# Attention and two feed-forward stages on one core: GpSimd rounds the weight combinations itself, two of them use one stage, and queries' loads stand ahead of quads' weights in the queue of transfers

## The chip, the core and the metric

The kernel runs on one core of a Trainium2 chip. The metric is device time in microseconds of one execution (lower is better). The engines are TensorE (PE in the rows; PEld are its weight loads), VectorE (DVE), ScalarE (ACT), GpSimd (POOL) and SyncE (SP), whose queue issues nearly all transfers. Each engine runs its own list of instructions in order, and semaphores tie the lists together.

## What is computed

All data is float32. There are 4608 tokens (8 batches of 576), with 512 features.

```python
x = attention(q, k, v)              # 8 heads of 64, softmax inside chunks of 64 tokens
xn = (x - mean(x)) / sqrt(var(x) + 1e-6) * g_ln
x = x + max(xn @ w_ch1, 0) @ w_ch2  # 512 -> 2048 -> 512
h = max(x @ w_in, 0)                # 512 -> 1024
conv = sum of 3 taps of h along the sequence, per feature
out = (h * sigmoid(conv)) @ w_out   # 1024 -> 512
```

## The kernel before

**Splitting.** A float32 operand is kept as two parts, `hi` (rounded to the type float32r) and `lo` (the rest), and a product takes three matmuls: hi·hi, hi·lo, lo·hi (lines 596 to 598 and 748 to 750, tiles whose names end in h and l).

**Chunks.** The tokens are worked in nine chunks of 512 (0 to 8). While the feed-forward stage of chunk j runs, the attention of chunk j+1 is slipped in, in four groups of 128 tokens; group (c, g) is group g of chunk c. `values_and_scores(c, g)` on TensorE multiplies group g's probabilities with its values (line 644) and, interleaved, forms the next group's scores (line 610), so it waits for the next group's queries and keys to land. Two slots of `qv_sb` and `k_sb` hold the groups; `load_group` on SP refills a slot once the values of the group in it are done (semaphore `value_done`). VectorE makes the probabilities of a group (lines 1212 to 1234), TensorE turns them (line 634).

**Chunks 0 and 1** use the weights `w1` and `w2` as they are: for each of 16 tiles f of hidden features, `up` (12 matmuls) and, two tiles later, `down` (12 matmuls). In chunk 1 the attention of chunk 2 is done at f = 3, 5, 7, 9; the last of these is `values_and_scores(2, 3)`, which also needs group (3, 0). After tile 11 come the sums for the normalisation of chunk 2; after tile 13 VectorE inverts (line 1326) and scales (line 1333), after tile 14 it makes differences of blocks (line 1347), after tile 15 it splits the first block (line 1351).

**Chunks 2 to 8** multiply by `w1` with seven products of half-sized blocks in place of eight (`quad`, eight quads a chunk, `product` at lines 748 to 750). That needs four combinations of blocks of `w1` beside three plain blocks. All seven, split, lie in a scratch tensor in HBM, `wq_scratch`, from which `load_quad` fetches 1792 KB per quad into one of three slots. The slots lie over the SBUF of `w1`, whose tiles come free as chunk 1 passes them.

**The combinations** are made once, during chunk 1, for q = 0 to 7:

1. SP: `load_stage(q)` brings two tiles of `w1` to `stage_raw` (lines 458, 459).
2. GpSimd: four additions or subtractions of 128x256 (lines 568 to 573) fill `s_raw`.
3. ScalarE: `cast_combos(q)` rounds the four to `s_hi` (line 981). It stands in ScalarE's own list in hidden tile f = q + 6 of chunk 1 (`COMBOS_AT`).
4. GpSimd: `s_lo` = `s_raw` - `s_hi` (line 575, written over `s_raw`).
5. SP: `store_combos(q)` writes both to `wq_scratch` (lines 464, 465).

There are two stages (sets of these buffers), used in turn: q % 2. Stage 0 lies over tiles that chunk 1 has done with after four hidden tiles, stage 1 after six (`STAGE_TILES`). GpSimd starts a combination in a used stage when its store has landed (`combos_out`). SP's list is one queue: a wait in it holds everything behind it. Before a quad may start, TensorE waits for its weights; the first block of chunk 2, taken by ScalarE (`take_block`, line 1016) and VectorE (line 1351), waits for all combinations to have landed, as `th`, `tl` and `wq` lie over the stages.

**In the quads** SP issues `load_quad(n)` when quad n-3 is done (`p3_done`), and after the quads 1 to 4 a `load_group`.

The last part (w_in, the taps and w_out, for eight batches) follows chunk 8 and is not touched.

Of the kernel before, what the change touches and what calls it, by code (L numbers as in the profile page):

```python
# [35 lines left out]
NC = T // NT  # L36
GP = GC // 2
# [14 lines left out]
RSTD_AT = 1  # L52
SUM_AT, MEAN_AT, SQSUM_AT, VAR_AT, SCALE_AT, BLOCK_AT = 9, 10, 11, 12, 13, 14
QUADS = 8
NEXT_GROUPS = {2: 0, 4: 1}
COMBOS_AT = {f: f - 6 for f in range(6, 14)}
BLOCK_QUADS = {1: 0, 2: 1, 3: 2, 4: 3}
MEAN_QUAD, VAR_QUAD = 5, 6
SEVEN = 7
# [17 lines left out]
def build(nc, qv, kk, g_ln, w1, w2, w_in, conv_w, w_out, out):  # L77
# [6 lines left out]
    def at(name, shape, dt, offset):  # L84
        return nc.alloc_sbuf_tensor_at(name, [P, *shape], dt, offset=offset)
# [26 lines left out]
    SLOTS = 2  # L112
# [45 lines left out]
    STAGES, STAGE_TILES = 2, (4, 6)  # L158
# [5 lines left out]
    s_raw = [at(f"s_raw{i}", [4, 2 * P], F32, sums_at[i]) for i in range(STAGES)]  # L164
    s_lo = [at(f"s_lo{i}", [4, 2 * P], F32R, sums_at[i]) for i in range(STAGES)]
    s_hi = [at(f"s_hi{i}", [4, 2 * P], F32R, sums_hi_at[i]) for i in range(STAGES)]

    def slot_of_quad(n):
        return (n + 1) % WSLOTS
# [80 lines left out]
    def hidden_before(j, half=None):  # L250
        return half * FT if half is not None else (j + 1) * FT
# [146 lines left out]
    with block:  # L398
# [3 lines left out]
        def _(sp):  # L402
# [49 lines left out]
                sp.dma_start(wq_dram[:, :, 1, s_at, :], w1l[:, tiles, cols].bitcast(F32)).then_inc(plain_out, 16)  # L452

            def load_stage(q):
                i, use = q % STAGES, q // STAGES
                if use:
                    sp.wait_ge(s_all, 2 * (q - STAGES) + 2)
                sp.dma_start(stage_raw[i][:, 0, :], w1[:, q, :]).then_inc(stage_in[i], 16)
                sp.dma_start(stage_raw[i][:, 1, :], w1[:, q + QUADS, :]).then_inc(stage_in[i], 16)

            def store_combos(q):
                i, use = q % STAGES, q // STAGES
                sp.wait_ge(combos_made[i], use + 1)
                sp.dma_start(wq_dram[:, q, 0, SEVEN - 4:SEVEN, :], s_hi[i][:, :, :].bitcast(F32)).then_inc(combos_out[i], 16)
                sp.dma_start(wq_dram[:, q, 1, SEVEN - 4:SEVEN, :], s_lo[i][:, :, :].bitcast(F32)).then_inc(combos_out[i], 16)
# [7 lines left out]
            sp.wait_ge(plain_out, 6 * 16)  # L473
            sp.wait_ge(ffn1_done, hidden_before(1) + STAGE_TILES[0])
            load_stage(0)
            load_group(2, 3)
            sp.wait_ge(ffn1_done, hidden_before(1) + STAGE_TILES[1])
            load_stage(1)
            store_combos(0)
            load_stage(2)  # L480
            for q in range(1, QUADS):
                if q in NEXT_GROUPS:
                    load_group(3, NEXT_GROUPS[q])
                store_combos(q)
                if q + 2 < QUADS:
                    load_stage(q + 2)
            sp.wait_ge(ffn1_done, hidden_before(1) + 2 * SEVEN)
            load_quad(0)
            for i in range(STAGES):
                sp.wait_ge(combos_out[i], 32 * (QUADS // STAGES))  # L490
            sp.wait_ge(ffn1_done, hidden_before(2))
            load_quad(1)
            load_quad(2)
            for n in range(WSLOTS, ALL_QUADS):
                c, q = FIRST_QUADS + (n - WSLOTS) // QUADS, (n - WSLOTS) % QUADS
                if c + 1 < NC and q - 1 in BLOCK_QUADS:
                    after_next = (c + 1) * GP + BLOCK_QUADS[q - 1] + SLOTS
                    if after_next < NG:
                        load_group(after_next // GP, after_next % GP)
                load_quad(n)  # L500
                if n == WO_LOAD:
                    sp.wait_ge(block_lo, SEVEN * CHUNKS_BY_QUADS)
                    sp.dma_start(stage_wo_raw[:, :, :], w_out.rearrange("(f p) n -> p f n", p=P)).then_inc(wo_raw_in, 16)
                if n in WO_STORES:
                    upto = WO_STORES[n]
                    tiles = slice(upto - GT // 2, upto)
                    sp.wait_ge(wo_split, upto)
                    sp.dma_start(wo_dram[:, 0, tiles, :], stage_wo_hi[:, tiles, :].bitcast(F32)).then_inc(wo_out, 16)
                    sp.dma_start(wo_dram[:, 1, tiles, :], stage_wo_lo[:, tiles, :].bitcast(F32)).then_inc(wo_out, 16)
                    if upto == GT:  # L510
                        sp.wait_ge(wo_out, 4 * 16)
                        sp.dma_start(wi_raw[:, :, :], w_in.rearrange("(k p) n -> p k n", p=P)).then_inc(weights_in[-1], 16)
# [32 lines left out]
        def _(pool):  # L545
# [12 lines left out]
            for p in SPLITS[SPLIT_EARLY:]:  # L558
                split_lo(pool, p)
            for q in range(QUADS):  # L560
                i, use = q % STAGES, q // STAGES
                pool.wait_ge(stage_in[i], 32 * (use + 1))
                if use:
                    pool.wait_ge(combos_out[i], 32 * use)
                first, second = stage_raw[i][:, 0, :], stage_raw[i][:, 1, :]
                a11, a12, a21, a22 = first[:, 0:2 * P], first[:, 2 * P:], second[:, 0:2 * P], second[:, 2 * P:]
                sums = s_raw[i]
                nc.gpsimd.tensor_tensor(sums[:, 0, :], a21, a22, ALU.add).then_inc(s_one, 1)
                nc.gpsimd.tensor_tensor(sums[:, 2, :], a11, a21, ALU.subtract).then_inc(s_all, 1)
                pool.wait_ge(s_one, q + 1)  # L570
                nc.gpsimd.tensor_tensor(sums[:, 1, :], sums[:, 0, :], a11, ALU.subtract).then_inc(s_two, 1)
                pool.wait_ge(s_two, q + 1)
                nc.gpsimd.tensor_tensor(sums[:, 3, :], a12, sums[:, 1, :], ALU.subtract).then_inc(s_all, 1)
                pool.wait_ge(s_cast, q + 1)
                nc.gpsimd.tensor_tensor(s_lo[i][:, :, :], sums[:, :, :], s_hi[i][:, :, :].bitcast(F32),
                                        ALU.subtract).then_inc(combos_made[i], 1)
# [347 lines left out]
        def _(act):  # L924
# [48 lines left out]
                cols = summed(c, n)  # L973
                nc.scalar.copy(ln_hi[:, cols], ln_sum[:, cols]).then_inc(lnh_done, 1)

            def cast_combos(q):
                i, use = q % STAGES, q // STAGES
                act.wait_ge(s_all, 2 * q + 2)
                if use:
                    act.wait_ge(combos_out[i], 32 * use)  # L980
                nc.scalar.copy(s_hi[i][:, :, :], s_raw[i][:, :, :]).then_inc(s_cast, 1)

            def chunk(j, attend, score_next=False):
                for f in range(FT):
                    if attend and f in VALUE_AT and (score_next or VALUE_AT[f] + 1 < GP):
# [3 lines left out]
                        store_x2(j - 1)  # L989
                    if attend and f in TURN_AT:  # L990
                        take_turned(j + 1, TURN_AT[f])
                    if f in COMBOS_AT:
                        cast_combos(COMBOS_AT[f])
                    if attend:
                        if f == SUM_AT:
                            hi_of_sum(j + 1, 1)
# [7 lines left out]
            def take_block(c, i):  # L1004
                m = c - FIRST_QUADS
                if m == 0:
                    act.wait_ge(ffn1_done, hidden_before(FIRST_QUADS))
                    for stage in range(STAGES):
                        act.wait_ge(combos_out[stage], 32 * (QUADS // STAGES))
                else:  # L1010
                    act.wait_ge((p1_done, p6_done, p7_done, p2_done, p2_done, p4_done, p3_done)[i], QUADS * m)
                if xn_blocks[i][0] in ("T1", "T2", "T3", "T4"):
# [601 lines left out]
```

## Time and profile before

| What | Value |
|---|---|
| Time, three runs | 1286.8, 1288.85, 1289.98 us; median 1288.85 |
| Profiled execution | 1285.96 us, of which the span of its records is 1284.2 us |
| TensorE busy (matmuls) | 1261.6 us, 98% of the span |
| VectorE, ScalarE, GpSimd busy | 61%, 36%, 9% |
| Mean granted clock of TensorE | 0.996 of full |
| Transfers | 200.6 MB, 156 GB/s over the span |

Times in rows are microseconds from the start of the span, durations in the groups by line nanoseconds. An idle time in square brackets is followed by what ended it. "issue" as its end means that the profile shows no releaser; it can be a semaphore of a transfer as well as the engine's own issuing.

### The profile page before, as it was taken

What the parts mean: (1) busy time and instruction counts of PE and PEld (TensorE: products, weight loads), DVE (VectorE), ACT (ScalarE), POOL (GpSimd) and SP (SyncE); (2) the same over time, 40 slices, a digit from 0 to 9 for tenths busy, and PEclk for the clock granted to TensorE, in tenths of its full rate; (3) what the DMA queues carried; (4) which work ended last, traced back from release to release, by engine and by line L of the source; (5) the groups of instructions that cost most, each with busy time, mean ns of one, the idle gap of its engine ahead of it and who ended that gap; (6) DMA issues with size and microseconds to landing.
All of it is one profiled execution on the core that took longest, in us unless ns stands there. A gap on an engine that the chain in (4) does not pass through costs nothing.

```text
span 1284.2 us, 23828 instructions
## 1 busy us (share of the span) xinstructions
PE 1261.6 (98%) x9762; PEld 1137.1 (89%) x9762; DVE 789.4 (61%) x1364; ACT 464.9 (36%) x930; POOL 119.1 (9%) x121
## 2 busy tenths in 40 slices
PE   7999989899999999999999999999999999999998
PEld 7999877788888888888888888999998999999987
DVE  6666657657667667567567557336865666756661
ACT  4733224334334334334334333225633333323330
POOL 3900066000000000000000000440000000000000
PEclk9999999899999999999999999999999999999999
DMA  9126346755654564554654645855120110101001
GB/s 353 61 73 222 116 177 251 287 205 196 230 191 187 214 231 187 192 228 173 234 205 166 240 172 207 310 217 202 37 71 17 62 69 17 61 32 45 33 17 58
DMA packets 48941, 200.58 MB, mean 156 GB/s; under 512 B 4049, under 2 KB 10193, under 8 KB 40401
## 3 DMA queue, kind: packets, MB, share of 16 engines
q1 hardware_dynamic: 44096, 189.82, 39.2%
q10 hardware_dynamic: 4752, 9.44, 1.9%
q8 instruction: 69, 1.13, 0.4%
q14 instruction: 24, 0.19, 0.0%
HBM read 161.50 MB, written 37.75 MB: 155 GB/s over the span
## 4 chain that ended last, share of the span: by engine, by line
PE 97%; DMA 1%; DVE 1%; issue 1%; ACT 0%; SPq 0%; ACTq 0%
PE ps L596 24%; PE ps L597 23%; PE ps L598 23%; PE ps L748 8%; PE ps L750 7%; PE ps L749 7%; PE ps L644 3%; PE ps L634 1%; PE ps L610 1%; DMA wq<-wq_scratch 1%; PE ps L677 0%; PE ps L676 0%; DMA k_sb<-in_kk 0%; DVE row_sum L1224 0%; PE ps L683 0%
## 5 line engine op out<-in xcount | busy, mean ns | idle before, releaser
L596 PE MATMUL ps<-hh,w2h 128*128 128x512 f32 (+1 forms) x528 | 196.5, 372 | 0.0
L597 PE MATMUL ps<-hl,w2h 128*128 128x512 f32 (+1 forms) x528 | 194.3, 368 | 0.0
L598 PE MATMUL ps<-hh,w2l 128*128 128x512 f32 (+1 forms) x528 | 192.6, 365 | 0.0
L748 PE MATMUL ps<-xnh,wq 128*128 128x256 f32 x448 | 126.6, 283 | 5.1 <-DMA wq<-wq_scratch 5.1
L1388 DVE TENSOR_TENSOR sum_sb<-ps,snap_sb 128x256 f32<-128x256 f32 x56 | 23.8, 424 | 169.4 <-PE ps L750 169.4
L749 PE MATMUL ps<-xnl,wq 128*128 128x256 f32 x448 | 127.0, 283 | 0.0
L750 PE MATMUL ps<-xnh,wq 128*128 128x256 f32 x448 | 126.9, 283 | 0.0
L598 PEld LDWEIGHTS ps<-hh,w2l 128*128 128x128 f32 x528 | 100.0, 189 | 17.1
L1150 ACT ACTIVATE h_pad<-ps 128x576 f32<-128x576 f32 x64 | 41.7, 652 | 198.9 <-PE ps L598 198.8
L597 PE MATMUL ps<-wol,gh 128*128 128x512 f32 x288 | 112.4, 390 | 0.0
L598 PE MATMUL ps<-woh,gl 128*128 128x512 f32 x288 | 112.4, 390 | 0.0
L596 PE MATMUL ps<-woh,gh 128*128 128x512 f32 x288 | 112.2, 389 | 0.0
L596 PEld LDWEIGHTS ps<-hh,w2h 128*128 128x128 f32 x528 | 100.7, 191 | 11.2
L597 PEld LDWEIGHTS ps<-hl,w2h 128*128 128x128 f32 x528 | 100.7, 191 | 9.5
L1534 DVE SCALAR_TENSOR_TENSOR conv<-h_pad,cw_sb,conv 128x576 f32<-128x576 f32 x128 | 104.5, 817 | 5.6 <-ACT conv L1156 5.5
L1528 DVE TENSOR_SCALAR conv<-h_pad,cw_sb 128x576 f32<-128x576 f32 x56 | 29.1, 520 | 118.9 <-ACT h_pad L1150 118.9
L748 PE MATMUL ps<-th,wq 128*128 128x256 f32 x336 | 98.1, 292 | 0.5 <-ACT snap_sb L1031 0.5
L750 PE MATMUL ps<-th,wq 128*128 128x256 f32 x336 | 95.2, 283 | 0.0
L749 PE MATMUL ps<-tl,wq 128*128 128x256 f32 x336 | 95.1, 283 | 0.0
L748 PEld LDWEIGHTS ps<-xnh,wq 128*128 128x128 f32 x448 | 85.8, 191 | 10.4 <-DMA wq<-wq_scratch 5.5
L749 PEld LDWEIGHTS ps<-xnl,wq 128*128 128x128 f32 x448 | 85.8, 192 | 4.4
L750 PEld LDWEIGHTS ps<-xnh,wq 128*128 128x128 f32 x448 | 85.8, 192 | 0.0
(147 smaller groups left out, 3096.8 us busy)
## 6 DMA issues: line engine op xcount, KB each, us to landing
wq<-wq_scratch SPq DMA_DIRECT2D x56, 1792.0 KB, 6.7
qv_sb<-in_qv SPq DMA_DIRECT2D x34, 512.0 KB, 7.5
y_raw<-x_scratch SPq DMA_DIRECT2D x8, 1152.0 KB, 5.6
out<-o_sb SPq DMA_DIRECT2D x36, 256.0 KB, 2.0
k_sb<-in_kk SPq DMA_DIRECT2D x34, 256.0 KB, 7.7
w_raw<-in_w SPq DMA_DIRECT2D x8, 1024.0 KB, 11.0
x_scratch<-x_cur ACTq DMA_DIRECT2D x5, 1024.0 KB, 6.1
stage_raw<-in_w SPq DMA_DIRECT2D x16, 256.0 KB, 4.2
```

Of the source, the lines that this page charges most:

```text
L596: nc.tensor.matmul(o, wh, xh, start=first, stop=False)
L597: nc.tensor.matmul(o, wh, xl, start=False, stop=False)
L598: return nc.tensor.matmul(o, wl, xh, start=False, stop=last)
L610: mm = nc.tensor.matmul(ps_score(c, gl_)[h, to], qv_of[h, cols], k_of[h, cols], start=True, stop=True)
L644: mm = nc.tensor.matmul(ps_val(c, gl_)[e, to], qv_of[u, (8 + p) * QC:(9 + p) * QC], probT[u, p * QC:(p + 1) * QC], start=True, stop=True)
L748: nc.tensor.matmul(o, wh, xh, start=start and k == 0, stop=False, skip_group_check=True)
L749: nc.tensor.matmul(o, wh, xl, start=False, stop=False, skip_group_check=True)
L750: mm = nc.tensor.matmul(o, wl, xh, start=False, stop=k == 1, skip_group_check=True)
L1150: nc.scalar.activation(h_pad[:, f % GSLOTS, 1:S + 1].rearrange("p (s n) -> p s n", s=2), ps_gate(f), ACT.Relu).then_inc(relu_done, 1)
L1388: nc.vector.tensor_tensor(sum_22, ps_five, snap_v, ALU.add).then_inc(two_added, 1)
L1528: nc.vector.tensor_scalar(c, h, cw_sb[:, f, 0:1], None, ALU.mult).then_inc(tap0_done, 1)
L1534: nc.vector.scalar_tensor_tensor(c, h, cw_sb[:, f, t:t + 1], c, ALU.mult, ALU.add).then_inc(tap_done, 1)
```

## The change

GpSimd does the rounding of step 3 itself, directly after the sums, and ScalarE no longer has it in its list. The combinations 0 and 1 both use stage 0, the even ones from 2 on use stage 1, the odd ones stage 0 (`stage_of`). SP's list changes in four places: `load_stage(1)` moves ahead of the load of group (2, 3); `load_stage(2)` ahead of the first store; the load of group (3, 0) from ahead of the third store to ahead of the second; and the first `load_quad` from behind the last store to ahead of it. In the quads each `load_group` stands ahead of the `load_quad` that follows the same quad, where it stood behind it.

```diff
--- before.py
+++ after.py
@@ -52,8 +52,7 @@
 RSTD_AT = 1
 SUM_AT, MEAN_AT, SQSUM_AT, VAR_AT, SCALE_AT, BLOCK_AT = 9, 10, 11, 12, 13, 14
 QUADS = 8
-NEXT_GROUPS = {2: 0, 4: 1}
-COMBOS_AT = {f: f - 6 for f in range(6, 14)}
+NEXT_GROUPS = {1: 0, 4: 1}
 BLOCK_QUADS = {1: 0, 2: 1, 3: 2, 4: 3}
 MEAN_QUAD, VAR_QUAD = 5, 6
 SEVEN = 7
@@ -164,6 +163,11 @@
     s_raw = [at(f"s_raw{i}", [4, 2 * P], F32, sums_at[i]) for i in range(STAGES)]
     s_lo = [at(f"s_lo{i}", [4, 2 * P], F32R, sums_at[i]) for i in range(STAGES)]
     s_hi = [at(f"s_hi{i}", [4, 2 * P], F32R, sums_hi_at[i]) for i in range(STAGES)]
+
+    def stage_of(q):
+        return (0, 0) if q == 0 else (0, (q + 1) // 2) if q % 2 else (1, q // 2 - 1)
+
+    STAGE_USES = (QUADS // 2 + 1, QUADS // 2 - 1)
 
     def slot_of_quad(n):
         return (n + 1) % WSLOTS
@@ -452,14 +456,14 @@
                 sp.dma_start(wq_dram[:, :, 1, s_at, :], w1l[:, tiles, cols].bitcast(F32)).then_inc(plain_out, 16)
 
             def load_stage(q):
-                i, use = q % STAGES, q // STAGES
+                i, use = stage_of(q)
                 if use:
-                    sp.wait_ge(s_all, 2 * (q - STAGES) + 2)
+                    sp.wait_ge(s_all, 2 * (q - STAGES if q > 1 else 0) + 2)
                 sp.dma_start(stage_raw[i][:, 0, :], w1[:, q, :]).then_inc(stage_in[i], 16)
                 sp.dma_start(stage_raw[i][:, 1, :], w1[:, q + QUADS, :]).then_inc(stage_in[i], 16)
 
             def store_combos(q):
-                i, use = q % STAGES, q // STAGES
+                i, use = stage_of(q)
                 sp.wait_ge(combos_made[i], use + 1)
                 sp.dma_start(wq_dram[:, q, 0, SEVEN - 4:SEVEN, :], s_hi[i][:, :, :].bitcast(F32)).then_inc(combos_out[i], 16)
                 sp.dma_start(wq_dram[:, q, 1, SEVEN - 4:SEVEN, :], s_lo[i][:, :, :].bitcast(F32)).then_inc(combos_out[i], 16)
@@ -473,28 +477,28 @@
             sp.wait_ge(plain_out, 6 * 16)
             sp.wait_ge(ffn1_done, hidden_before(1) + STAGE_TILES[0])
             load_stage(0)
+            load_stage(1)
             load_group(2, 3)
             sp.wait_ge(ffn1_done, hidden_before(1) + STAGE_TILES[1])
-            load_stage(1)
-            store_combos(0)
             load_stage(2)
-            for q in range(1, QUADS):
+            for q in range(QUADS):
                 if q in NEXT_GROUPS:
                     load_group(3, NEXT_GROUPS[q])
+                if q == QUADS - 1:
+                    sp.wait_ge(ffn1_done, hidden_before(1) + 2 * SEVEN)
+                    load_quad(0)
                 store_combos(q)
-                if q + 2 < QUADS:
+                if 3 <= q + 2 < QUADS:
                     load_stage(q + 2)
-            sp.wait_ge(ffn1_done, hidden_before(1) + 2 * SEVEN)
-            load_quad(0)
             for i in range(STAGES):
-                sp.wait_ge(combos_out[i], 32 * (QUADS // STAGES))
+                sp.wait_ge(combos_out[i], 32 * STAGE_USES[i])
             sp.wait_ge(ffn1_done, hidden_before(2))
             load_quad(1)
             load_quad(2)
             for n in range(WSLOTS, ALL_QUADS):
                 c, q = FIRST_QUADS + (n - WSLOTS) // QUADS, (n - WSLOTS) % QUADS
-                if c + 1 < NC and q - 1 in BLOCK_QUADS:
-                    after_next = (c + 1) * GP + BLOCK_QUADS[q - 1] + SLOTS
+                if c + 1 < NC and q in BLOCK_QUADS:
+                    after_next = (c + 1) * GP + BLOCK_QUADS[q] + SLOTS
                     if after_next < NG:
                         load_group(after_next // GP, after_next % GP)
                 load_quad(n)
@@ -558,7 +562,7 @@
             for p in SPLITS[SPLIT_EARLY:]:
                 split_lo(pool, p)
             for q in range(QUADS):
-                i, use = q % STAGES, q // STAGES
+                i, use = stage_of(q)
                 pool.wait_ge(stage_in[i], 32 * (use + 1))
                 if use:
                     pool.wait_ge(combos_out[i], 32 * use)
@@ -571,6 +575,8 @@
                 nc.gpsimd.tensor_tensor(sums[:, 1, :], sums[:, 0, :], a11, ALU.subtract).then_inc(s_two, 1)
                 pool.wait_ge(s_two, q + 1)
                 nc.gpsimd.tensor_tensor(sums[:, 3, :], a12, sums[:, 1, :], ALU.subtract).then_inc(s_all, 1)
+                pool.wait_ge(s_all, 2 * q + 2)
+                nc.gpsimd.tensor_copy(s_hi[i][:, :, :], sums[:, :, :]).then_inc(s_cast, 1)
                 pool.wait_ge(s_cast, q + 1)
                 nc.gpsimd.tensor_tensor(s_lo[i][:, :, :], sums[:, :, :], s_hi[i][:, :, :].bitcast(F32),
                                         ALU.subtract).then_inc(combos_made[i], 1)
@@ -973,13 +979,6 @@
                 cols = summed(c, n)
                 nc.scalar.copy(ln_hi[:, cols], ln_sum[:, cols]).then_inc(lnh_done, 1)
 
-            def cast_combos(q):
-                i, use = q % STAGES, q // STAGES
-                act.wait_ge(s_all, 2 * q + 2)
-                if use:
-                    act.wait_ge(combos_out[i], 32 * use)
-                nc.scalar.copy(s_hi[i][:, :, :], s_raw[i][:, :, :]).then_inc(s_cast, 1)
-
             def chunk(j, attend, score_next=False):
                 for f in range(FT):
                     if attend and f in VALUE_AT and (score_next or VALUE_AT[f] + 1 < GP):
@@ -989,8 +988,6 @@
                         store_x2(j - 1)
                     if attend and f in TURN_AT:
                         take_turned(j + 1, TURN_AT[f])
-                    if f in COMBOS_AT:
-                        cast_combos(COMBOS_AT[f])
                     if attend:
                         if f == SUM_AT:
                             hi_of_sum(j + 1, 1)
@@ -1006,7 +1003,7 @@
                 if m == 0:
                     act.wait_ge(ffn1_done, hidden_before(FIRST_QUADS))
                     for stage in range(STAGES):
-                        act.wait_ge(combos_out[stage], 32 * (QUADS // STAGES))
+                        act.wait_ge(combos_out[stage], 32 * STAGE_USES[stage])
                 else:
                     act.wait_ge((p1_done, p6_done, p7_done, p2_done, p2_done, p4_done, p3_done)[i], QUADS * m)
                 if xn_blocks[i][0] in ("T1", "T2", "T3", "T4"):
```

Lines of the changed kernel are four higher in this part. On SP, from the first store of a combination, the list of before reads as follows (`stage_raw_92`, `s_hi_98`, `s_lo_96` are stage 0, `_93`, `_99`, `_97` stage 1; `qv_sb` and `k_sb` are a group's load, here that of (3, 0)):

```order
L464 DMA wq_scratch<-s_hi_98 128x1024 [waits combos_made0]
L465 DMA wq_scratch<-s_lo_96 128x1024
L458 DMA stage_raw_92<-in_w 128x512 [waits s_all]
L459 DMA stage_raw_92<-in_w 128x512
L464 DMA wq_scratch<-s_hi_99 128x1024 [waits combos_made1]
L465 DMA wq_scratch<-s_lo_97 128x1024
L458 DMA stage_raw_93<-in_w 128x512 [waits s_all]
L459 DMA stage_raw_93<-in_w 128x512
L409 DMA qv_sb<-in_qv 128x1024 [waits value_done]
L410 DMA k_sb<-in_kk 128x512
L464 DMA wq_scratch<-s_hi_98 128x1024 [waits combos_made0]
L465 DMA wq_scratch<-s_lo_96 128x1024
```

In the changed kernel SP's list from the first `load_stage` is this; the two group loads are those of (2, 3) and (3, 0):

```order
L462 DMA stage_raw_92<-in_w 128x512 [waits ffn1_done,plain_out]
L463 DMA stage_raw_92<-in_w 128x512
L462 DMA stage_raw_92<-in_w 128x512 [waits s_all]
L463 DMA stage_raw_92<-in_w 128x512
L413 DMA qv_sb<-in_qv 128x1024 [waits value_done]
L414 DMA k_sb<-in_kk 128x512
L462 DMA stage_raw_93<-in_w 128x512 [waits ffn1_done]
L463 DMA stage_raw_93<-in_w 128x512
L468 DMA wq_scratch<-s_hi_98 128x1024 [waits combos_made0]
L469 DMA wq_scratch<-s_lo_96 128x1024
L413 DMA qv_sb<-in_qv 128x1024 [waits value_done]
L414 DMA k_sb<-in_kk 128x512
```

The load of group (3, 0) now has one store ahead of it and waits for `value_done` alone; before it stood behind two stores, each waiting for a combination.

SP at the end of the combinations and into the quads (`wq_84`, `wq_85`, `wq_83` are the three slots of quads' weights), before:

```order
L464 DMA wq_scratch<-s_hi_98 128x1024 [waits combos_made0]
L465 DMA wq_scratch<-s_lo_96 128x1024
L464 DMA wq_scratch<-s_hi_99 128x1024 [waits combos_made1]
L465 DMA wq_scratch<-s_lo_97 128x1024
L470 DMA wq_84<-wq_scratch 128x3584 [waits ffn1_done]
L470 DMA wq_85<-wq_scratch 128x3584 [waits ffn1_done,combos_out1,combos_out0]
L470 DMA wq_83<-wq_scratch 128x3584
L470 DMA wq_84<-wq_scratch 128x3584 [waits p3_done]
L470 DMA wq_85<-wq_scratch 128x3584 [waits p3_done]
L409 DMA qv_sb<-in_qv 128x1024 [waits value_done]
L410 DMA k_sb<-in_kk 128x512
L470 DMA wq_83<-wq_scratch 128x3584 [waits p3_done]
```

and now:

```order
L468 DMA wq_scratch<-s_hi_99 128x1024 [waits combos_made1]
L469 DMA wq_scratch<-s_lo_97 128x1024
L474 DMA wq_84<-wq_scratch 128x3584 [waits ffn1_done]
L468 DMA wq_scratch<-s_hi_98 128x1024 [waits combos_made0]
L469 DMA wq_scratch<-s_lo_96 128x1024
L474 DMA wq_85<-wq_scratch 128x3584 [waits ffn1_done,combos_out1,combos_out0]
L474 DMA wq_83<-wq_scratch 128x3584
L474 DMA wq_84<-wq_scratch 128x3584 [waits p3_done]
L413 DMA qv_sb<-in_qv 128x1024 [waits value_done]
L414 DMA k_sb<-in_kk 128x512
L474 DMA wq_85<-wq_scratch 128x3584 [waits p3_done]
L413 DMA qv_sb<-in_qv 128x1024 [waits value_done]
```

The first load of a slot moved ahead of the last store, and each group's load moved one slot load up.

On GpSimd, from the third sum of combination 0, before:

```order
L571 TENSOR_TENSOR s_raw_94<-s_raw_94,stage_raw_92 128x256 [waits s_one]
L573 TENSOR_TENSOR s_raw_94<-stage_raw_92,s_raw_94 128x256 [waits s_two]
L575 TENSOR_TENSOR s_lo_96<-s_raw_94,s_hi_98 128x1024 [waits s_cast]
L568 TENSOR_TENSOR s_raw_95<-stage_raw_93 128x256 [waits stage_in1]
L569 TENSOR_TENSOR s_raw_95<-stage_raw_93 128x256
L571 TENSOR_TENSOR s_raw_95<-s_raw_95,stage_raw_93 128x256 [waits s_one]
```

and now:

```order
L575 TENSOR_TENSOR s_raw_94<-s_raw_94,stage_raw_92 128x256 [waits s_one]
L577 TENSOR_TENSOR s_raw_94<-stage_raw_92,s_raw_94 128x256 [waits s_two]
L579 CAST s_hi_98<-s_raw_94 128x1024 [waits s_all]
L581 TENSOR_TENSOR s_lo_96<-s_raw_94,s_hi_98 128x1024 [waits s_cast]
L572 TENSOR_TENSOR s_raw_94<-stage_raw_92 128x256 [waits combos_out0,stage_in0]
L573 TENSOR_TENSOR s_raw_94<-stage_raw_92 128x256
```

The cast stands in GpSimd's list in place of a wait for ScalarE's, and combination 1 takes stage 0, for which it waits until the store of combination 0 has landed.

## Rows read from the trace of the kernel before

**Rows 1.** The page's busy times and shares of the span.
```profile
PE 1261.6 (98%) x9762; PEld 1137.1 (89%) x9762; DVE 789.4 (61%) x1364; ACT 464.9 (36%) x930; POOL 119.1 (9%) x121
```

**Rows 2.** Waits of TensorE: us in total, times, longest.
```profile
PE ps L748 <- DMA wq<-wq_scratch: 5.1, 1, 5.1
PE ps L644 <- issue: 4.5, 3, 3.3
PE ps L634 <- DVE prob L1234: 1.2, 2, 0.6
```

**Rows 3.** Stretches: length, busy (count) per engine, granted clock, DMA share, GB/s.
```profile
178.39:181.73 3.34, 0.00 (x1) 0.03 (x1) 0.00 (x0) 0.00 (x0) 3.34 (x3) 1.00 0.83 332
182.82:186.56 3.74, 3.74 (x15) 2.96 (x10) 3.03 (x4) 0.51 (x1) 0.55 (x1) 0.54 0.76 257
143.00:223.70 80.70, 76.70 (x511) 62.26 (x509) 47.06 (x59) 24.78 (x36) 44.39 (x40) 0.98 0.53 193
223.70:228.79 5.09, 0.00 (x0) 0.00 (x1) 3.58 (x6) 1.66 (x3) 0.00 (x0) 0.88 0.97 397
228.79:234.28 5.49, 5.49 (x19) 4.91 (x20) 1.29 (x2) 1.41 (x3) 0.00 (x0) 0.50 1.01 431
```

**Rows 4.** Timeline of SP: start, us, line, transfer issued.
```profile
156.22 0.33 SPq L458 DMA_DIRECT2D stage_raw<-in_w  x1
...
176.48 0.46 SPq L409 DMA_DIRECT2D qv_sb<-in_qv  x1
...
220.52 4.24 SPq L470 DMA_DIRECT2D wq<-wq_scratch  x3
...
438.01 0.43 SPq L409 DMA_DIRECT2D qv_sb<-in_qv  x1
...
450.38 0.33 SPq L470 DMA_DIRECT2D wq<-wq_scratch  x1
```

**Rows 5.** VectorE takes the values of group (2, 2).
```profile
165.97 0.69 DVE L1244 COPY x_cur<-ps 128x512 f32<-128x512 f32 x1 [2.98 <-PE ps L644]
```

**Rows 6.** The chain that ended last, near the 447th microsecond.
```profile
446.51 0.38 issue
```

**Rows 7.** Timeline of GpSimd in chunk 1, with idle time before.
```profile
149.41 0.74 POOL L573 TENSOR_TENSOR s_raw<-stage_raw,s_raw 128x256 f32<-128x256 f32 x1
163.77 2.38 POOL L575 TENSOR_TENSOR s_lo<-s_raw,s_hi 128x1024 fp32r<-128x1024 f32 x1 [13.61 <-ACT s_hi L981]
...
217.08 2.58 POOL L575 TENSOR_TENSOR s_lo<-s_raw,s_hi 128x1024 fp32r<-128x1024 f32 x1 [1.16 <-ACT s_hi L981]
```

**Rows 8.** Lines of GpSimd by shape: busy us, mean ns, idle before.
```profile
L575 POOL TENSOR_TENSOR s_lo<-s_raw,s_hi 128x1024 fp32r<-128x1024 f32 x8 | 19.3, 2417 | 27.3 <-ACT s_hi L981 27.3
L579 POOL CAST stage_wo_hi<-stage_wo_raw 128x512 fp32r<-128x512 f32 x8 | 5.3, 660 | 582.4 <-DMA stage_wo_raw<-in_w_out 582.4
```

**Rows 9.** Landing of the stores of `s_lo`, from issue.
```profile
DMA to landing us min/median/max: 3.5/3.9/5.6
```

**Rows 10.** Landing of the loads of `k_sb`, from issue.
```profile
DMA to landing us min/median/max: 3.5/7.7/8.9
```

**Rows 11.** TensorE's last `up` matmul of tile 13 in chunk 1.
```profile
209.71 0.39 PE L598 MATMUL ps<-xnh,w1l 128*128 128x512 f32 x1
```

**Rows 12.** ScalarE takes the first block of chunk 2.
```profile
223.97 0.62 ACT L1016 CAST xnh<-xc 128x512 fp32r<-128x512 f32 x1 [2.37 <-DMA wq_scratch<-s_lo]
```

**Rows 13.** VectorE inverts and scales in chunk 1.
```profile
213.26 3.35 DVE L1326 RECIPROCAL ln_sum<-ln_sum 128x256 f32<-128x256 f32 x2
216.65 4.88 DVE L1333 SCALAR_TENSOR_TENSOR xc<-xc,g_sb,ln_sum 128x512 f32<-128x512 f32 x4
```

**Rows 14.** VectorE's scaling in a later chunk, with GpSimd idle.
```profile
314.48 2.73 DVE L1333 SCALAR_TENSOR_TENSOR xc<-xc,g_sb,ln_sum 128x512 f32<-128x512 f32 x4
```

**Rows 15.** VectorE's small addition beside GpSimd's subtraction.
```profile
171.61 2.08 DVE L1224 TENSOR_SCALAR row_sum<-row_sum 128x8 f32<-128x8 f32 x1
```

**Rows 16.** All of that addition: ns min/median/max, first and last start.
```profile
L1224 DVE TENSOR_SCALAR row_sum<-row_sum x36: 171/172/2092, 9.8 to 744.1; 128x8 f32<-128x8 f32 x36
```

## Prediction

> **What bounds the kernel now.** I read the page's busy times first: TensorE has matmuls under way for 98% of the span [rows 1], no other engine comes near. So only what TensorE waits for, and what lowers its clock, can be won. The list of its waits is short [rows 2]: 5.1 us once for quads' weights, 4.5 us in three times on line 644 with the releaser "issue", 1.2 us for turned probabilities. The stretches put a price on the two long ones [rows 3]. At 178.39 TensorE stands for 3.34 us, and the 3.74 us of matmuls behind it run at a granted clock of 0.54. At 223.70 it stands for 5.09 us, and the next 5.49 us run at 0.50, the level of 1.2 GHz. At 1.00 (2.4 GHz) these matmuls would need 0.54 x 3.74 and 0.50 x 5.49 us, so the low clock costs 1.72 and 2.75 us. The two places together cost 12.9 us.
>
> What ends each wait: the first is `values_and_scores(2, 3)`, which needs the group (3, 0). SP's timeline has no group load between the combinations' stores until 176.48 [rows 4], and TensorE goes on 5.2 us after it. The slot was free at 165.97, when VectorE took the values that release it [rows 5]; for 10 us SP was held behind combinations. The second is the transfer of `wq`, issued at 220.52 behind the last store [rows 4]. A small third: at 446.51 the chain has 0.38 us of "issue" again [rows 6], 8.5 us after a group load at 438.01 [rows 4]; with its like it is 4.5 - 3.34 = 1.1 us [rows 2, 3].
>
> **The change part by part.**
>
> *Rounding on GpSimd.* Combination 0 had its sums ready at 149.41 + 0.74 = 150.15, and GpSimd then stood 13.61 us for ScalarE's cast [rows 7], which stands at a later hidden tile in ScalarE's list. Now the cast follows at once. The trace has no 128x1024 cast on GpSimd. Below: 1.05 to 1.3 us, from a 128x512 one (mean 660 ns [rows 8]) at 1.6 to 2 times that. Above: 2.42 us, the subtraction of the same shape [rows 8]. I take 1.2 us, since operation and types are those of the lower row. The handing over to ScalarE and back took 1.16 us [rows 7], so a combination takes as long as before: GpSimd was busy 44.39 us for eight [rows 3], 5.55 each, and with 1.2 us this is 6.75 us.
>
> *When the combinations are done.* Combination 0 is ready at 150.15 + 1.2 + 2.4 = 153.8. SP first issues `load_stage(2)` at 156.22 [rows 4], then the store at about 157.1, its second half at 157.5. It lands 3.9 us later by the median, 5.6 at most [rows 9], at 161.4 to 163.1; this wait is new, as combination 1 now uses the same stage. Seven more take 7 x 6.75 = 47.3 us: the last is made at 208.7, against 217.08 + 2.58 = 219.66 before [rows 7]. With the late landing and half a microsecond more for each (stretched by VectorE, or waiting for its stage's load) it is 213.9. The last store's second half is issued 0.4 us on and lands at 213.0; at the slow end, with 5.6 us, at 219.9.
>
> *The load of group (3, 0).* SP is free for it from 158 on and issues it at 166.0. It lands after 7.7 us by the median and 8.9 at most [rows 10], by 175.4, and is needed at 178.39. The stall of 3.34 us and its low clock of 1.72 us are gone: from there TensorE is 5.06 us earlier. What is late next at that place is nothing within 3 us. The second store, made at 168.1, is not held by it.
>
> *The first weights.* TensorE's last `up` matmul of tile 13 ends at 210.1 [rows 11], now 205.0; there SP may issue the first `load_quad`. It took 8.3 us in a full queue (220.52 to 228.79 [rows 3, 4]), so it lands near 213.4. TensorE is through with chunk 1 at 223.70 - 5.06 = 218.6. Weights are no limit any more.
>
> *What is late next at the start of the quads.* Two chains. (a) The last store: when it has landed, ScalarE takes the block (0.62 us), which before waited 2.37 us for exactly that [rows 12], and VectorE 0.7 us: TensorE can start 1.35 us after landing, at 214.4, slow end 221.3, against 218.6. (b) VectorE: from 205.0 on it has ScalarE's relu (0.6), its own subtraction (0.7), the inversion (3.35 [rows 13]), the scaling, and six more of about 0.7 us (four differences, one hidden tile, the block). The scaling took 4.88 us beside GpSimd's last subtraction [rows 7, 13] and 2.73 us with GpSimd idle [rows 14]. That is 205.0 + 4.65 + 2.73 + 4.2 = 216.6, or 218.7 with the long scaling; hidden tile 14 or 15 can add up to 0.7 us. So I leave 0.5 us of the wait of 5.09. An idle time of 0.6 us at line 634 [rows 2] was not followed by a low clock: the mean of 0.98 over the 80.7 us from 143 on is the stretch at 0.54 alone (1.72 of 80.7 [rows 3]). So the low clock's 2.75 us go too.
>
> *Queries ahead of weights in the quads.* The load is issued when the values are done, not when the quad ends: values begun at 446.89 [rows 6] are done at about 448, the quad ends at 450.38 [rows 4], so it lands 2 to 3 us before it did, more than the wait of 0.4 to 0.7; the two waits left, 1.1 us, go. A `load_quad` is still issued at the end of its quad and is needed two quads later, over 20 us on (a quad is 450.38 - 438.01 = 12.4 us [rows 4]), and it lands in 8.3 us even in a full queue; two group transfers ahead of it are covered. If that cover were gone it would cost the 2 us of such a load.
>
> *ScalarE without eight casts* costs and gives nothing at 36% busy, but for its share in (b).
>
> Sum: 3.34 + 1.72 + 5.09 - 0.5 + 2.75 + 1.1 = 13.5 us. The profiled execution takes 1285.96 us, so 1272.5; it lies 2.9 us under the median of the runs. The median of the changed kernel should be 1288.85 - 13.5 = 1275.4 us.
>
> **The rivals.**
>
> *A: the blocks come late* (17%). At the slow end of (a), TensorE starts at 221.3 and stands for 2.7 us in place of 0.5, and the clock may fall again (0 to 2.75 us). For it: the spread of landings and the new wait of combination 1. Against it: 4 us of slack in the middle values. Gain 8.6 to 11.3, time 1277.5 to 1280.3.
>
> *B: the cast costs like the subtraction* (7%), 2.42 us. Seven times 1.2 us more: the last made at 217.2, TensorE starts at 222.9, stands 4.3 us and the clock falls. Gain 5.06 + 1.1 + 0.8 = 7.0, time 1281.9. Against it: the casts of [rows 8].
>
> *C: the stall at 178 stays* (6%), if "issue" there is not the load, so that part of the change does not do what it says: gain 13.5 - 5.06 = 8.4, time 1280.4. Against it: the load's 5.2 us, inside the 3.5 to 8.9 of its like [rows 10].
>
> *D, the slower side: GpSimd and VectorE hold each other up* (6%). VectorE's small addition at 171.61 took 2.08 us, where 0.17 is the median [rows 15, 16], and it ended with GpSimd's subtraction. ScalarE's cast had no part in that; GpSimd's may. If VectorE holds back each of the six GpSimd instructions of a combination by 0.5 us, it takes 9.75 us, the last is made at 229.7, TensorE starts at 235.3 against 228.79: 6.5 lost less 1.1, so 1294.3. It turns to a loss when a combination takes more than 9.0 us. Against it: of 44.39 us for eight [rows 3], unhindered ones (0.74 x 4 + 2.38 [rows 7]) would take 42.7, so the holding is now 0.2 us per combination, not 3. I split its 6% between no change and slower.
>
> The rule beside this rival: the Trainium skill, "SBUF — State Buffer", section "Who interferes with whom", has GpSimd and VectorE share one pair of ports, where the loser waits for the whole instruction, and ScalarE never waits. It speaks against moving the cast. By that rule the trace agrees for the addition of 2.08 us; on the size of the loss it says less than the 0.2 us.
>
> **How the numbers follow.** The forecast has 64%, its own range is 1273 to 1278 us (half a microsecond to 1 either way in each of three terms, and the medians' own spread of some 1.5). A, B and C are all faster. No change that this measurement can tell is 0.3%, 3.9 us. Faster: 64 + 17 + 7 + 6 = 94%; same 3%, slower 3%. The range 1272 to 1282.5 takes in A, B and C and leaves out D and tails.
>
> **What would show it.** Right: no "issue" wait near 178 and the next matmuls at 1.00; GpSimd's casts near 1.2 us and its last subtraction ending by 214; TensorE going from chunk 1 to the first quad within 1 us near 218.6 at full clock; the group load in the quads issued before the quad's end. Wrong: a cast of over 2 us, an idle time above 2 us at the start of the quads with a clock of 0.5, VectorE's lines 1326 and 1333 stretched, or a wait of TensorE that is not in [rows 2].

## The result and the profile after

The changed kernel takes 1272.01 us (median of four runs, 1271.75 to 1273.11), the kernel before on the same chip 1287.82 (four runs). The ratio is 0.9878 with a 95% interval of 0.9860 to 0.9897: 1.2% faster. The forecast was 1275.4 us, a gain of 13.5; measured were 15.8 by the medians. The time itself is 3.4 us under the forecast, 1 us below the forecast's own range of 1273 to 1278 and barely inside the wider one, which starts at 1272; of these 3.4 us, 1.0 is the kernel before, whose median is now 1287.82 where the forecast started from 1288.85. The profiled executions give 1285.96 - 1271.87 = 14.1 us, against a forecast of 1272.5 for the profiled one.

The page of the changed kernel has this in the place of [rows 1]:

```profile
PE 1256.7 (99%) x9762; PEld 1133.1 (89%) x9762; DVE 784.3 (62%) x1364; ACT 456.8 (36%) x922; POOL 127.8 (10%) x129
```

TensorE's waits, in the place of [rows 2] (us in total, times, longest; lines of TensorE are six higher, those of the other two engines up to three lower):

```profile
PE ps L616 <- DMA k_sb<-in_kk: 6.5, 2, 4.9
PE ps L650 <- ACT probT L939: 1.6, 2, 0.8
PE ps L754 <- DVE xnl L1348: 0.7, 1, 0.7
PE ps L640 <- DVE prob L1231: 0.5, 1, 0.5
PE ps L754 <- ACT snap_sb L1028: 0.5, 1, 0.5
PE ps L682 <- DVE ln_lo L1269: 0.4, 1, 0.4
```

The wait for quads' weights and the one for "issue" are gone from the list. What is left in the middle of the kernel is 0.7 us of line 754, the first product of the quads, which now waits for VectorE's block. The 6.5 us belong to the start of the kernel.

Three stretches of the changed kernel, in the place of [rows 3] (length, then busy time and count of PE, PEld, DVE, ACT, POOL, granted clock, DMA share, GB/s): the place of the first stall, the idle time before the quads, and the quads' first microseconds.

```profile
165.00:182.00 17.00, 17.00 (x165) 13.93 (x156) 9.64 (x14) 2.83 (x6) 16.41 (x15) 1.00 0.68 232
218.01:218.68 0.67, 0.00 (x0) 0.03 (x1) 0.67 (x2) 0.42 (x1) 0.00 (x0) 1.00 0.22 64
218.68:224.30 5.62, 5.62 (x36) 5.10 (x37) 3.65 (x6) 3.20 (x7) 0.00 (x0) 1.00 1.00 429
```

TensorE is busy for all 17 us, at full clock; it stands 0.67 us in place of 5.09; and behind it the granted clock is 1.00 where it was 0.50 [rows 3]. The quads begin at 218.68 in place of 228.79.

SP's timeline, in the place of [rows 4]: the first store of a combination, the load of group (3, 0), the first load of quads' weights and the last store:

```profile
157.52 0.43 SPq L469 DMA_DIRECT2D wq_scratch<-s_lo  x1
165.47 0.33 SPq L413 DMA_DIRECT2D qv_sb<-in_qv  x1
...
205.93 0.71 SPq L474 DMA_DIRECT2D wq<-wq_scratch  x1
...
212.47 0.43 SPq L469 DMA_DIRECT2D wq_scratch<-s_lo  x1
```

GpSimd, in the place of [rows 7]: the first cast and subtraction, the first sum of combination 1 and the last cast and subtraction:

```profile
150.16 1.04 POOL L579 CAST s_hi<-s_raw 128x1024 fp32r<-128x1024 f32 x1
151.28 2.38 POOL L581 TENSOR_TENSOR s_lo<-s_raw,s_hi 128x1024 fp32r<-128x1024 f32 x1
162.75 0.74 POOL L572 TENSOR_TENSOR s_raw<-stage_raw 128x256 f32<-128x256 f32 x1 [9.09 <-DMA wq_scratch<-s_lo]
...
208.03 1.04 POOL L579 CAST s_hi<-s_raw 128x1024 fp32r<-128x1024 f32 x1
209.15 2.93 POOL L581 TENSOR_TENSOR s_lo<-s_raw,s_hi 128x1024 fp32r<-128x1024 f32 x1
```

And VectorE's scaling and first block, in the place of [rows 13]:

```profile
209.08 4.88 DVE L1330 SCALAR_TENSOR_TENSOR xc<-xc,g_sb,ln_sum 128x512 f32<-128x512 f32 x4
...
217.85 0.68 DVE L1348 TENSOR_TENSOR xnl<-xc,xnh 128x512 fp32r<-128x512 f32 x1
```

The cast takes 1.04 us. Combination 1 waits 9.09 us for the store of combination 0, 5.2 us from its issue at 157.52. The last combination is made at 212.08, 7.6 us sooner than before, and the scaling beside the last subtraction again takes 4.88 us. VectorE works without a pause from 205.69 to the end of the first block, so it is its chain that TensorE waits for.

### The profile page after: what moved, and what is told of

It reads as the page before. It is cut to its first block, busy times and chain, and to the rows that moved or that the text cites. A ratio compares the mean times of both kernels' runs of the same rounds, so it can differ in the third digit from the quotient of the medians.

```text
span 1270.1 us, 23822 instructions
## 1 busy us (share of the span) xinstructions
PE 1256.7 (99%) x9762; PEld 1133.1 (89%) x9762; DVE 784.3 (62%) x1364; ACT 456.8 (36%) x922; POOL 127.8 (10%) x129
## 4 chain that ended last, share of the span: by engine, by line
PE 97%; DVE 2%; ACT 1%; issue 0%; DMA 0%; SPq 0%; DVEq 0%; ACTq 0%
PE ps L602 23%; PE ps L603 23%; PE ps L604 23%; PE ps L754 8%; PE ps L755 7%; PE ps L756 7%; PE ps L650 3%; PE ps L640 1%; PE ps L616 1%; DVE ln_sum L1263 0%; PE ps L682 0%; PE ps L683 0%; DMA k_sb<-in_kk 0%; DVE ln_sum L1323 0%; DVE xc L1330 0%
```

## The experiments

The theory (P): the 12.9 us of the two stalls and their low clock came back because GpSimd no longer stood 13.6 us for a cast placed at a later hidden tile; the group loads in the quads add 1.1. The main rival (Q): the moves in SP's list, that of group (3, 0) and of the first slot load, and the common stage carry their own shares.

**Rounding on GpSimd alone.** The kernel before with:

```diff
+                pool.wait_ge(s_all, 2 * q + 2)
+                nc.gpsimd.tensor_copy(s_hi[i][:, :, :], sums[:, :, :]).then_inc(s_cast, 1)
...
-                    if f in COMBOS_AT:
-                        cast_combos(COMBOS_AT[f])
```

> The kernel before with one edit: GpSimd rounds, ScalarE does not. Stages in turn, SP's list and the quads as before. Theory P (the rounding's wait for a later hidden tile held everything): the first combination is made at 153.8 in place of 166.15, so SP is through its first two stores by about 168 and issues the load of group (3, 0) by about 170 even behind them; it lands by 175 to 179 against a need at 178.4, so the stall there is 0 to 0.7 us at full clock. The last combination is made near 208, the weights' load behind its store lands near 217, and TensorE starts the quads near 218.7. Gain against before 12 to 13 us, 1.1 less than the full change. Rival Q (each part of the change carries its own share, the group load's new place carries the first 5.06 us): the stall at 178 stays at over 2 us and the gain is 8 us or less.

Measured: 1274.76 us, ratio 0.9904 (0.9889 to 0.9919), 12.7 us less than before and 2.75 more than the full change, where P had 1.1. SP's load of group (3, 0) in this kernel, still behind two stores; two rows of TensorE's waits (the other rows are the start of the kernel and two that the kernel before has too); and the stretch from before the old first stall to the first quad, with the one behind it:

```profile
170.64 0.48 SPq L409 DMA_DIRECT2D qv_sb<-in_qv  x1
```

```profile
PE ps L636 <- DVE prob L1234: 2.2, 2, 1.3
PE ps L646 <- issue: 1.2, 2, 0.9
```

```profile
176.50:219.17 42.67, 42.67 (x248) 35.14 (x248) 29.51 (x37) 12.05 (x20) 32.08 (x28) 1.00 0.69 252
219.17:224.70 5.53, 5.53 (x37) 5.01 (x36) 3.17 (x5) 3.20 (x7) 0.00 (x0) 1.00 1.00 407
```

The load is issued at 170.64 where it was 176.48 [rows 4], early enough without being moved. The 1.2 us of "issue" are two waits late in the quads, of 0.3 and 0.9; of the 2.2 us at line 636, 1.3 belong to the start of the kernel. From 176.50 to the quads TensorE is busy throughout, at full clock, and it stays there. P holds, Q does not. Not tried is the rounding left on ScalarE but at earlier hidden tiles; so the runs do not separate the cast's place in ScalarE's list from its being on ScalarE. For the place speak the idle times of [rows 7]: 13.61 us for the first cast, 1.16 for the last.

**The load of group (3, 0) alone.** The kernel before with `NEXT_GROUPS = {1: 0, 4: 1}`.

> The kernel before with one edit: the load of group (3, 0) stands ahead of the second store instead of the third. Theory P: the load is issued behind the first store and stage load at about 169 and lands before 178.4, the first stall of 3.34 us and its low clock of 1.72 us go; ScalarE's casts follow TensorE, so the combinations end some 5 us earlier too, near 215, but TensorE is through with chunk 1 earlier by the same amount and stands 5 us before the quads as before, at half clock afterwards. Gain 5 us (4 to 6), with one stall of about 5 us left. Rival Q agrees on the 5 us; a rival by which 'issue' at 178 is not the load has a gain of 0 and the stall still there.

Measured: 1281.36 us, ratio 0.9956 (0.9941 to 0.9971), 6.1 us less, just over the 4 to 6 of P. Its waits:

```profile
PE ps L748 <- DMA wq<-wq_scratch: 5.4, 1, 5.4
PE ps L644 <- issue: 1.2, 2, 1.0
```

The first stall is gone (this "issue" is again late in the quads), so "issue" at 178 was the load: rival C of the prediction falls. The stall before the quads stands, as P said, since ScalarE's casts only move with TensorE.

**All but the rounding.** The changed kernel with `cast_combos` back on ScalarE at hidden tiles 6 to 13, as in the kernel before, its stages by `stage_of`.

> The changed kernel with the rounding back on ScalarE at the same hidden tiles as before (6 to 13); the stage of the first two, SP's order and the quads stay changed. Theory P: the first stall goes by the group load's place (5 us), but the second combination now also waits for the first one's store (landing near 170) and the rest follow at 6.9 us: the last is made near 218 to 219, lands near 223, and TensorE starts the quads near 224.4 after 5 to 6 us of standing, at half clock. Gain 4 to 7 us against before; 8 us or more slower than the full change. Rival Q (the order of SP's list is what matters): within 3 us of the full change.

Measured: 1281.09 us, ratio 0.9948 (0.9934 to 0.9961), 6.4 us less than before and 9 more than the full change. The rows of the waits:

```profile
PE ps L681 <- DVE ln_lo L1277: 3.5, 2, 2.6
PE ps L753 <- DVE xnl L1356: 2.9, 1, 2.9
```

And the stretches behind the wait of 2.6 and behind that of 2.9 us:

```profile
192.33:197.50 5.17, 5.17 (x16) 4.08 (x17) 3.03 (x5) 2.40 (x4) 3.94 (x5) 0.67 0.96 356
226.47:232.00 5.53, 5.53 (x23) 4.83 (x24) 2.35 (x4) 2.39 (x7) 0.00 (x0) 0.69 0.96 407
```

The price is in part another than expected. A cast that waits for GpSimd holds up all behind it in ScalarE's list; TensorE's waits show the sums for the normalisation late (3.5 us in two waits at line 681) and the first block late (2.9 us). Behind both the clock is partly down: 0.33 x 5.17 and 0.31 x 5.53 are 1.7 us each. Together that is 9.8 us, less the 1.1 of the same two rows in the changed kernel 8.7, against 9 measured. TensorE starts the quads at 226.47, where 224.4 was expected.

**The quads' loads alone, and all but these.** The edit, on the kernel before, and reversed on the changed one:

```diff
-                if c + 1 < NC and q - 1 in BLOCK_QUADS:
-                    after_next = (c + 1) * GP + BLOCK_QUADS[q - 1] + SLOTS
+                if c + 1 < NC and q in BLOCK_QUADS:
+                    after_next = (c + 1) * GP + BLOCK_QUADS[q] + SLOTS
```

> The kernel before with one edit: in the quads each group's load stands ahead of the slot load that follows the same quad. Theory P: the two waits of 0.4 and 0.7 us on line 644 late in the quads go, gain 1.1 us, which five rounds may or may not tell from none; nothing gets worse, as slot loads have over 20 us. Rival: the group's 768 KB ahead of the slot load bring a wait for quads' weights, seen as a wait of line 748 on the transfer of wq; then 0 or slower.

> The changed kernel with each group's load in the quads behind the slot load again. Theory P: 1 to 2.5 us slower than the changed kernel, with waits of line 650 on 'issue' of 0.3 to 1 us back in the quads, as one such edit alone gave 2.25 us on the kernel before. Rival (the 2.25 us were noise): no difference.

Measured: alone 1285.20 us, ratio 0.9981 (0.9972 to 0.9990), 2.25 us less than before. Taken out of the changed kernel: 1276.71 us, ratio to before 0.9908 (0.9893 to 0.9923), where the changed kernel has 0.9878: some 4 us. Neither is the 1.1 of the forecast, and the second is above the 1 to 2.5 expected of it. With the edit taken out, the waits are back:

```profile
PE ps L650 <- issue: 3.0, 5, 0.9
```

Five of them, 3.0 us, where the profiled execution of the kernel before had two of 1.1. The first and last start of the quads' first product show the length of the quads, in the kernel before, with the edit alone, in the changed kernel and with the edit taken out of it:

```profile
L748 PE MATMUL ps<-xnh,wq x448: 277/283/579, 228.8 to 870.7; 128*128 128x256 f32 x150
L748 PE MATMUL ps<-xnh,wq x448: 277/283/580, 228.3 to 868.6; 128*128 128x256 f32 x150
L754 PE MATMUL ps<-xnh,wq x448: 277/283/357, 218.7 to 856.7; 128*128 128x256 f32 x150
L754 PE MATMUL ps<-xnh,wq x448: 277/283/356, 220.1 to 861.7; 128*128 128x256 f32 x150
```

These are 641.9, 640.3, 638.0 and 641.6 us (the first two hold some 2.75 us of low clock each): the edit is worth 1.6 us where two waits fell in the profiled execution and 3.6 where five did. The last kernel also reaches the quads 1.4 us later than the changed one, though their lists are the same up to there, so part of the difference between them is not the edit's.

SP's timeline in the kernel with the edit taken out, at one quad's end, and below it the changed kernel's at the corresponding one:

```profile
440.25 0.33 SPq L474 DMA_DIRECT2D wq<-wq_scratch  x1
440.62 0.43 SPq L413 DMA_DIRECT2D qv_sb<-in_qv  x1
```

```profile
435.04 0.33 SPq L413 DMA_DIRECT2D qv_sb<-in_qv  x1
...
437.34 0.33 SPq L474 DMA_DIRECT2D wq<-wq_scratch  x1
```

In the first the group's load follows the slot load by 0.4 us; in the changed kernel it goes 2.3 us ahead of it. It also lands faster: `k_sb` by 4.3 us in the median over the kernel in place of 7.7 [rows 10] (7.8 with the edit taken out, 4.4 with the edit alone): what differs is that no 1792 KB stand ahead of it in the queue. Against the quad's end they are issued 2.3 + 0.4 = 2.7 us sooner and land 3.4 us faster, so they come 6 us sooner, not the 2 to 3 of the prediction.

**The stages in turn again.** The changed kernel with `stage_of(q)` giving `(q % STAGES, q // STAGES)`, and `load_stage(1)` behind tile 6 as before.

> The changed kernel with the stages in turn again (combination 1 in stage 1, which comes free two hidden tiles later), SP's list fitted to it, all else changed. Theory P (only the rounding's place matters for the combinations): GpSimd starts combination 1 at 160 to 161 instead of 162.75, when stage 1's load has landed instead of the first store; the last is made 1 to 2 us earlier, which nobody waits for, as VectorE's block is what TensorE waits for; time within 0.5 us of the changed kernel. Rival S (the common stage is what starts the combinations early): they start later, and TensorE stands over 2 us before the quads.

> The changed kernel with the stages in turn, a second time, to compare with the changed kernel on one chip. By its profile TensorE no longer stands before the quads (0.7 us less) and GpSimd's last subtraction overlaps VectorE's scaling less. Theory P: 0.3 to 1.2 us faster than the changed kernel. Rival: no difference.

Measured: 1270.88 us, ratio 0.9863 (0.9848 to 0.9878), and a second time 1270.56 us (four runs, 1270.02 to 1271.58), ratio 0.9862 (0.9846 to 0.9878). The changed kernel beside the second:

> The changed kernel unchanged, beside the two others of this call on one chip. 1271.5 to 1273, ratio to before 0.986 to 0.989.

1272.16 us (1271.53 to 1272.72), ratio 0.9872 (0.9856 to 0.9889). The common stage is no help, so rival S falls. GpSimd starts combination 1 at 160.38 and 159.59 us in these two, as P said, but P's first forecast, within 0.5 us of the changed kernel, missed, and the 1.6 us on one chip are above the 0.3 to 1.2 expected of the second: starting the last subtraction earlier was worth something. The common stage costs 1.1 to 1.6 us by the medians; four runs each hardly overlap, but the intervals of the ratios do, so this is not settled beyond doubt.

**The two edits that are left.** The kernel before with the rounding on GpSimd and the quads' order; stages and the rest of SP's list as before.

> The kernel before with two edits: GpSimd rounds, and in the quads each group's load stands ahead of the slot load. Stages in turn and SP's list up to the quads stay as before. Theory P (these two carry all of the change, the common stage and the other three moves in SP's list nothing): within 1 us of the full change, 1271 to 1273. Rival R (the moves in SP's list carry the rest): 2 us or more slower than the full change, as with the rounding alone (2.75 us slower), with a stall before the quads or at line 646 in chunk 1.

Measured: 1271.05 us (1270.44 to 1272.39), ratio 0.9866 (0.9849 to 0.9882), 1.1 us under the full change on the same chip. Two small edits carry all of it. The last subtraction on GpSimd and VectorE's scaling in this kernel:

```profile
206.52 2.40 POOL L577 TENSOR_TENSOR s_lo<-s_raw,s_hi 128x1024 fp32r<-128x1024 f32 x1
```

```profile
209.26 2.74 DVE L1333 SCALAR_TENSOR_TENSOR xc<-xc,g_sb,ln_sum 128x512 f32<-128x512 f32 x4
```

In the changed kernel with stages in turn, second run:

```profile
207.36 2.40 POOL L580 TENSOR_TENSOR s_lo<-s_raw,s_hi 128x1024 fp32r<-128x1024 f32 x1
```

```profile
208.41 3.89 DVE L1329 SCALAR_TENSOR_TENSOR xc<-xc,g_sb,ln_sum 128x512 f32<-128x512 f32 x4
```

With the subtraction starting at 206.52, 207.36 and, in the changed kernel, 209.15, the four scalings take 2.74, 3.89 and 4.88 us. In the first two TensorE has no wait before the quads in its list, in the changed kernel 0.7 us (in its second profile the scalings take 5.45 us and TensorE waits 1.2). So most of the common stage's cost is seen here: it makes GpSimd late enough to meet VectorE.

**More work on GpSimd, two doses.** The changed kernel with the rounding done twice, for combinations 5 and 6, or 2 to 6:

```diff
+                if q in (5, 6):
+                    nc.gpsimd.tensor_copy(s_hi[i][:, :, :], sums[:, :, :]).then_inc(s_twice, 1)
+                    pool.wait_ge(s_twice, (5, 6).index(q) + 1)
```

> The changed kernel with the rounding done twice for combinations 5 and 6 (same result): 2 x 1.1 = 2.2 us more on GpSimd. Last combination made near 214.3, landed near 218.9, TensorE starts the quads near 220.3 after about 2.7 us of standing in place of 0.7 to 1.1. If the clock stays up behind 2.7 us: 1.7 us slower than the changed kernel. If it falls: up to 4.5 us slower. This is the open point of rival A in the prediction.

> The changed kernel with the rounding done twice for combinations 2 to 6: 5.5 us more on GpSimd. Last combination made near 217.6, landed near 222.2, TensorE starts near 223.6 after some 5.5 us of standing and runs at the lower clock for some 5 us: 5 + 2.7 = 7.7 us slower than the changed kernel (range 5 to 8.5). This is the prediction's rival B by another way: what a cast of twice the price would have cost.

Measured: two more, 1275.59 us (ratio 0.9905, 0.9890 to 0.9920); five more, 1280.07 (0.9936, 0.9923 to 0.9949), so 3.6 and 8.1 us over the changed kernel, both within what was expected. The two doses' idle time and the stretch behind it:

```profile
218.00:220.63 2.63, 0.53 (x3) 0.13 (x2) 2.53 (x5) 1.49 (x3) 0.00 (x0) 1.00 0.55 150
220.63:226.00 5.37, 5.37 (x34) 4.85 (x35) 3.65 (x6) 3.17 (x8) 0.00 (x0) 1.00 0.95 403
```

```profile
217.49:224.77 7.28, 0.00 (x1) 0.03 (x1) 4.57 (x5) 1.49 (x3) 1.89 (x1) 0.65 0.67 244
224.77:230.30 5.53, 5.53 (x20) 4.91 (x21) 2.36 (x4) 1.67 (x5) 0.00 (x0) 0.53 0.92 391
```

In the profiled execution of the smaller dose, the one of 1273.80 us, TensorE stands 2.10 us and goes on at 1.00. The four executions have 1273.80, 1274.42, 1276.75 and 1277.55 us at mean clocks of 1.0, 1.0, 0.999 and 0.997: the last says that the clock fell somewhere in that execution; where, and whether the 0.999 says the same, is not shown. In the larger dose, after 7.28 us, it runs at 0.53. The smaller dose has the last combination made at 215.20 in place of 212.08 and the first quad at 220.63 in place of 218.68, so the slack was 3.1 - 1.95, about 1.2 us. With five more casts the last combination is made at 219.38, 7.3 us later, more than the 5.5 of the casts. The prediction's rival B, a cast of 2.4 us, is 9.6 us by its own terms for eight: it would have lost at least the 8.1, half of the gain and more than the 6.5 that B's sum gave. That is argued from the dose and was not run.

## Why the prediction was right, and where not

- *The first stall and its clock* (5.06 us): gone. Right, and that the wait was for this load is shown by the group load's edit alone. The load was issued at 165.47 against 166.0 forecast.
- *The rounding* (1.2 us): 1.04. A combination took 7.05 us (49.3 from 162.75 to 212.08, for seven) against 6.75: sums of 1.2 in place of 0.74 us beside VectorE, and 0.66 us for a stage's load. The last was made at 212.08, between the 208.7 and 213.9 of the prediction.
- *The start of the quads*: forecast 218.6 + 0.5 = 219.1, measured 218.68, with the clock at 1.00. VectorE's chain (b) was what TensorE waited for, with the long scaling of 4.88 us. The Trainium skill ("SBUF — State Buffer", section "Who interferes with whom") says that a VectorE instruction with two inputs in SBUF contends with a GpSimd instruction that reads SBUF. By that rule the trace agrees for the scaling: 4.88 us beside the subtraction, 2.74 without it. What it came to is no slower kernel but 0.7 us of stall, which the kernels with an earlier subtraction don't have.
- *The queries in the quads* (1.1 us): the mis-sized term. It measured 2.25 us on the kernel before (1.3 to 3.6 by the interval), and some 4 us on the changed one (roughly 1 to 7). I took it from the two waits of one profiled execution and let it stand as the whole. These waits come from transfers that land with no margin (7.7 us in the median and 8.9 at most [rows 10], against 8.5 from issue to use), so their number changes from execution to execution: two there, five in the run with the edit taken out.
- *The 2.3 us* by which the gain was above the forecast are this term and spread. Without it the forecast was 12.4 us, and the two kernels without it measured 12.7 (rounding alone) and 11.9 (all but the quads' loads). The kernel before has medians of 1287.45 (17 runs, 1284.91 to 1290.44), 1288.65 and 1288.64 us (ten runs; an eleventh of 2499.78 us is left out) beside the experiments, and its profiled execution was among the fast ones. That the measured 1272.01 us lies inside the wider range, which starts at 1272, is luck; its own range it missed by 1 us.
- *The moves in SP's list and the common stage*: I gave each its part of the path. The sum does not depend on this, as all was changed at once, but the account of what is needed was wrong. None of them is; with the rounding on GpSimd the old list is early enough.
- Rival D, GpSimd and VectorE holding each other up, is there on GpSimd's side at 0.3 us per combination, not at 3, and on VectorE's in the scaling: GpSimd was busy 53.40 us for eight, 6.68 each, where 4 x 0.74 + 1.04 + 2.38 is 6.38.

Open: whether the quads' loads are worth more on the changed kernel than on the one before. The medians say twice as much, the intervals overlap, and the profiled executions differ only in how many of the marginal waits fell.

## What to carry to other kernels

When an engine stands for another's instruction, look where that instruction is placed in the other's list: the 13.6 us for the first cast moved every store, and with them a group load and the weights of the next stage behind them in one queue. Of a change in several parts, try the smallest first; here two edits gave all, and the common stage seems to cost 1 us or more. Waits with little margin are not to be priced from one profile.

## What the hardware did that I had not expected

- A cast of 128x1024 float32 to float32r on GpSimd took 1.04 us, as long as ScalarE's (1.05 in the kernel before), while its subtraction of the same shape took 2.38.
- TensorE's clock did not fall after 2.10 us of standing in one execution. After 2.62 and 2.90 us (all but the rounding) it did, to a mean of 0.67 and 0.69 over the next 5 us, and after 3.34, 5.09 and 7.28 us to about one half.
- Moving 768 KB ahead of 1792 KB in the queue cut their landing from 7.7 to 4.3 us in the median, and the slot loads behind brought no wait.
